# Three score tiles in flight, turned units and value products sharing two banks, and an earlier load of the second pair

### What is the reference?

```python
q_bits = (np.einsum('bhsd,dk->bhsk', q, proj) > 0)          # 2 x 8 heads, 768 x 64, 6 bits
k_bits = (np.einsum('bhsd,dk->bhsk', k, proj) > 0)
mask = q_bucket[:, :, :, None] == k_bucket[:, :, None, :]
scores = scale * np.matmul(q, k.transpose(0, 1, 3, 2))
scores = np.where(mask, scores, -1000000000.0)
attn = np.exp(scores - np.max(scores, axis=-1, keepdims=True))
attn = attn / (np.sum(attn, axis=-1, keepdims=True) + 1e-09)
x = np.matmul(attn, v)                                      # -> 1536 tokens x 512
h = x @ w_in; g = s * np.maximum(h, 0.0)**2 + b; y = g @ w_out
# then: each token to its best of 8 experts, relu(y @ w1[e]) @ w2[e], times its gate
```

### What does the change do?

Three score banks, three `probs` tiles and three columns of `neg_max` are used by turns, so the scores of a tile wait for the exponential three tiles before. The two halves of a turned tile and the value products share banks 6 and 7; which half goes to which bank changes with each value product. TensorE puts the scores of tile t + 3 ahead of both halves of tile t. ScalarE copies both units in six of the twelve tiles, VectorE the second unit in the other six, and ScalarE's order around the value products is changed. A value product waits for the first unit of the tile just turned. The second pair takes its tiles head by head as the first does, its loads are issued sooner, and GpSimd places the masks of its first head ahead of the split of its second head. Values have one buffer in place of two. Parts of the diff that only rename counters or follow from these are left out.

```diff
@@ -29,8 +29,7 @@
 BIG = float(2.0**60)
 SCALE = HD**-0.5
-RING = 3
-
+BUFFERS = 3
 MASK_W = SEQ // 3
 PIECE = 1
...
@@ -38,16 +37,39 @@
 STRIP = 32
 STRIPS = 3
 GROUPS = (PAIRS + STRIPS - 1) // STRIPS
-PIECE_AT = {(0, 4): (1, 0), (0, 7): (1, 1), (0, 11): (1, 2), (1, 0): (1, 3), (1, 11): (1, 4), (2, 0): (1, 5),
-            (2, 11): (2, 0), (3, 0): (2, 1), (3, 11): (2, 2), (4, 0): (2, 3), (4, 11): (2, 4), (5, 0): (2, 5)}
+PIECE_AT = {(0, 7): (1, 0), (0, 10): (1, 1), (0, 11): (1, 2), (1, 0): (1, 3), (1, 1): (1, 4), (2, 0): (1, 5),
+            (2, 1): (2, 0), (3, 0): (2, 1), (3, 11): (2, 2), (4, 0): (2, 3), (4, 11): (2, 4), (5, 0): (2, 5)}
 MASK_TILES = (2, 3, 5, 6, 8, 9)
 MASK_UNITS = len(MASK_TILES)
-BACK_TILES = (1, 4, 7, 10)
-PV_STEPS = {7: (0, 0, 6), 1: (1, 0, 6)}
-FIRST_PV_STEPS = {10: (0, 0, 6)}
-SECOND_PV_STEPS = {7: (0, 0, 6), 2: (1, 0, 6)}
 BACK_PARTS = ((0, 2), (2, 3))
-OT_TILES = {11: 0, 5: 1}
+BACKS = CHUNKS_PER_PAIR * len(BACK_PARTS)
+EARLY = 2
+
+
+def back_tiles(prev_early):
+
+    return (4, 7, 10, 11) if prev_early else (1, 4, 7, 10)
+
+
+def value_step(c, early):
+
+    if c == 0:
+        return 10 if early else 7
+    return 2 if early else 1
+
+
+def acts_behind(tt, first, early, prev_early):
+
+    last = TILES_PER_PAIR
+    bursts = [(value_step(0, early), 0, 0)]
+    if not first:
+        bursts += [(value_step(1, prev_early), 1, 1), (value_step(0, prev_early) - last, 0, 1)]
+    for step, c, back in bursts:
+        if tt == step + 2:
+            return None, ()
+        if tt == step + 3:
+            return (c, back), (step + 1, step + 2)
+    return None, () if first and tt == 0 else (tt - 1,)
 TOK = BATCH * SEQ
 TT = TOK // P
...
@@ -167,10 +201,10 @@
         qb = [[sb(f"qb{b}{z}", [P, SEQ], F32R) for z in range(2)] for b in range(2)]
         ka = [[sb(f"ka{b}{z}", [P, SEQ], F32R) for z in range(2)] for b in range(2)]
         kb = [[sb(f"kb{b}{z}", [P, SEQ], F32R) for z in range(2)] for b in range(2)]
-        probs = [sb(f"probs{c}", [P, SEQ], F32) for c in range(2)]
+        probs = [sb(f"probs{c}", [P, SEQ], F32) for c in range(BUFFERS)]
         pt = [[sb(f"pt{c}{z}", [P, QT, CHUNK], F32) for z in range(2)] for c in range(CHUNKS_PER_PAIR)]
-        v_sb = [sb(f"v_sb{b}", [P, 2, QT, HD], F32) for b in range(2)]
-        neg_max = sb("neg_max", [P, 2], F32)
+        v_sb = sb("v_sb", [P, 2, QT, HD], F32)
+        neg_max = sb("neg_max", [P, BUFFERS], F32)
         assert place[0] <= base + 207 * 1024, place[0] - base
...
@@ -294,14 +328,16 @@
         ps = ctx.enter_context(nc.psum_tensor("ps", [P, 8, 512], F32))
         banks = ps[:, :, :].rearrange("p b f -> p (b f)")
-        PV = 7
-
-        def score_bank(z):
-            return banks[:, 1024 * z:1024 * z + SEQ]
-
-        def beside(z, n):
-
-            return ps[:, 2 * z + 1, 256:256 + n]
+
+        def score_bank(s):
+            return banks[:, 1024 * s:1024 * s + SEQ]
+
+        def beside(s, n):
+
+            return ps[:, 2 * s + 1, 256:256 + n]
+
+        def value_bank(c):
+            return ps[:, 6 + c, 0:CHUNK]
         def yT_bank(c, t):
...
@@ -319,8 +355,11 @@
         def y2_bank(s):
             return 5 if s < 2 or s % 2 else 7
-        def unit(tt, h):
-            return ps[:, 4 + (2 * tt + h) % RING, 0:HALF]
+        def unit(tt, h, first, early, prev_early):
+
+            done = 0 if first else 1 + (tt > value_step(1, prev_early))
+            done += tt > value_step(0, early)
+            return ps[:, 6 + (h + done) % 2, 0:HALF]
         const_in = sem("const_in")
...
@@ -464,10 +504,10 @@
             def load_v(i):
-                if i >= 2:
-                    sp.wait_ge(pv_done, (i - 1) * CHUNKS_PER_PAIR)
+                if i >= 1:
+                    sp.wait_ge(pv_done, i * CHUNKS_PER_PAIR)
                 for z in range(2):
-                    sp.dma_start(v_sb[i % 2][:, z, :, :], v[i * 2 + z, :, :, :]).then_inc(v_in[i % 2], 16)
+                    sp.dma_start(v_sb[:, z, :, :], v[i * 2 + z, :, :, :]).then_inc(v_in, 16)
             for c in (1, 0):
                 load_pairs(c, 0)
...
@@ -477,25 +517,30 @@
                     load_pairs(c, n)
             load_half(1)
             load_v(0)
-            for g in range(1, GROUPS):
+
+            def load_group(g):
+
                 for c in range(2):
                     for n in range(STRIPS * g, min(STRIPS * g + STRIPS, PAIRS)):
                         load_pairs(c, n)
+
+            sp.wait_ge(first_qa, 4)
+            load_head(1, 0)
+            load_group(1)
+            sp.wait_ge(qk_split, SECOND_SPLITS)
+            load_head(1, 1)
+            load_group(2)
             for dst, src in ((tri_sb[:, :], tri), (sb_sb[:, :], sb_rows), (wg_sb[:, :, :], w_gate),
                              (mid_sb[:, :, :], mod_id), (mb_sb[:, :, :], mod_bias)):
                 sp.dma_start(dst, src).then_inc(late_in, 16)
-            sp.wait_ge(first_qa, 4)
-            load_head(1, 0)
-            sp.wait_ge(qk_split, SECOND_SPLITS)
-            load_head(1, 1)
-            load_v(1)
             for i in range(2, PAIRS):
                 for z in range(2):
                     sp.wait_ge(qk_split, split_before(i - 1, z) + 6)
                     load_head(i, z)
-                load_v(i)
+                load_v(i - 1)
+            load_v(PAIRS - 1)
             def load_quarter(q, first):
...
@@ -633,7 +678,10 @@
             split_first()
             split_second()
-            for i in range(1, PAIRS):
+            for z in range(2):
+                split_qk(1, z)
+                place_masks(1, z)
+            for i in range(2, PAIRS):
                 for z in range(2):
                     split_qk(i, z)
                 for z in range(2):
...
@@ -744,72 +792,71 @@
             for u in range(3):
                 first_q_rows(1, u, q_rows1)
-            def exp(i, tt, first):
-                z = tt % 2
+            def exp(i, tt, first, early):
+                s = tt % BUFFERS
                 act.wait_ge(max_done, i * TILES_PER_PAIR + (tt + 1))
-                if tt >= 2:
-                    act.wait_ge(units_done, tile_unit(i, tt - 2, 1) + 1)
+                if tt >= BUFFERS:
+                    act.wait_ge(units_done, tile_unit(i, tt - BUFFERS, 1) + 1)
                 elif not first:
-                    act.wait_ge(units_done, tile_unit(i - 1, tt + TILES_PER_PAIR - 2, 1) + 1)
-                c, head, j = head_tile(tt, first)
+                    act.wait_ge(units_done, tile_unit(i - 1, tt + TILES_PER_PAIR - BUFFERS, 1) + 1)
+                c, head, j = head_tile(tt, early)
                 r = CHUNK_TILES * head + j % CHUNK_TILES
-                nc.scalar.activation(probs[z][:, :], score_bank(z), ACT.Exp, bias=neg_max[:, z:z + 1],
+                nc.scalar.activation(probs[s][:, :], score_bank(s), ACT.Exp, bias=neg_max[:, s:s + 1],
                                      accum_out=row_sum[:, c, r, 0:1]).then_inc(exp_done, 1)
-            def keep_unit(i, tt, first):
-
-                c, z, j = head_tile(tt, first)
-                if tt % TILES_PER_CHUNK == 0 and not first:
+            def keep_units(i, tt, first, early, prev_early):
+
+                c, z, j = head_tile(tt, early)
+                if j % CHUNK_TILES == 0 and z == 0 and not first:
                     act.wait_ge(pv_done, i * CHUNKS_PER_PAIR + (c - 1))
                 q = P * (j % CHUNK_TILES)
-                act.wait_ge(units_done, tile_unit(i, tt, 0) + 1)
-                nc.scalar.activation(pt[c][z][:, 0:3, q:q + P], unit(tt, 0).rearrange("p (k q) -> p k q", k=3),
-                                     ACT.Copy).then_inc(units_kept[0], 1)
+                for h in range(2 if tt in MASK_TILES else 1):
+                    act.wait_ge(units_done, tile_unit(i, tt, h) + 1)
+                    nc.scalar.activation(pt[c][z][:, 3 * h:3 * h + 3, q:q + P],
+                                         unit(tt, h, first, early, prev_early).rearrange("p (k q) -> p k q", k=3),
+                                         ACT.Copy).then_inc(units_kept, 1)
             def keep_oT(i, c, first):
                 act.wait_ge(pv_done, i * CHUNKS_PER_PAIR + (c + 1))
                 if not first:
-                    act.wait_ge(x_done, i * len(BACK_TILES) + (2 * c - 2))
-                nc.scalar.activation(oT[c][:, :], ps[:, PV, 0:CHUNK], ACT.Copy).then_inc(oT_done, 1)
+                    act.wait_ge(x_done, i * BACKS + (2 * c - 2))
+                nc.scalar.activation(oT[c][:, :], value_bank(c), ACT.Copy).then_inc(oT_done, 1)
             def round_x_cols(c, k):
                 nc.scalar.activation(xt_hi[c][:, k, :], x_cols[:, k, 512 * c:512 * c + 512],
                                      ACT.Copy).then_inc(xt_hi_done, 1)
-            def pair(i, first, second, last):
+            def pair(i, first, early, prev_early, earlier, last):
                 for tt in range(TILES_PER_PAIR):
-                    exp(i, tt, first)
-                    if second and tt == 0:
```

(231 more changed lines are left out.)

3 lines of the change are left out of this document (1 added, 2 removed).

### Where does the old version spend its time?

How to read it: one execution, slowest core, us unless ns; L and a number is a source line. 1 busy time by engine, 2 the same in 40 slices (tenths; PEclk the granted TensorE clock), 3 DMA queues, 4 the chain that set the end, 5 groups by cost and what they waited for, 6 DMA issues and landing times.

```text
span 718.6 us, 10761 instructions
## 1 busy us (share of the span) xinstructions
PE 683.9 (95%) x3646; PEld 523.2 (73%) x3646; DVE 389.2 (54%) x709; ACT 284.9 (40%) x532; POOL 238.8 (33%) x236
## 2 busy tenths in 40 slices
PE   7849999999999999999999999999999999999995
PEld 3626666666666767888888888888886688888884
DVE  6816766777667756648555634663377711144110
ACT  5705655666556743421222212223145232344221
POOL 4485557365575502007003500630000221112121
PEclk9969999999999999999999999999999999999998
DMA  9832130330303300001100300001135460101011
GB/s 300 238 89 74 37 110 20 93 103 9 111 25 116 117 2 0 1 0 60 59 0 1 116 0 0 0 1 59 58 119 190 136 231 31 58 31 46 30 60 48
DMA packets 22223, 49.93 MB, mean 69 GB/s; under 512 B 3288, under 2 KB 5720, under 8 KB 22168
## 3 DMA queue, kind: packets, MB, share of 16 engines
q1 hardware_dynamic: 19184, 41.07, 17.8%
q0 software_dynamic: 2480, 7.87, 3.3%
q10 hardware_dynamic: 504, 0.29, 0.1%
HBM read 42.92 MB, written 6.55 MB: 69 GB/s over the span
## 4 chain that ended last, share of the span: by engine, by line
PE 81%; DVE 6%; issue 3%; POOL 2%; SPq 2%; DMA 2%; ACT 2%; ACTq 0%; POOLq 0%; DVEq 0%
PE ps L1574 9%; PE ps L1535 7%; PE ps L1676 6%; PE ps L1678 6%; PE ps L1714 6%; PE ps L1677 6%; PE ps L1715 6%; PE ps L1716 6%; PE ps L1559 4%; PE ps L1774 3%; PE ps L1776 3%; PE ps L1775 3%; DVE neg_max L1055 3%; PE ps L1809 3%; PE ps L1807 3%
## 5 line engine op out<-in xcount | busy, mean ns | idle before, releaser
L757 ACT ACTIVATE probs<-ps,neg_max 128x768 f32<-128x768 f32 x96 | 86.5, 901 | 36.3 <-DVE neg_max L1055 35.6
L824 ACT ACTIVATE relu<-ps 128x512 f32<-128x512 f32 x48 | 28.7, 598 | 166.3 <-PE ps L1678 166.3
L1055 DVE TENSOR_REDUCE neg_max<-ps 128x1 f32<-128x768 f32 x96 | 91.0, 948 | 0.4 <-PE ps L1535 0.4
L1559 PE MATMUL ps<-cst,probs 128*128 128x128 f32 x576 | 80.1, 275 | 0.3 <-ACT probs L757 0.3
L1535 PE MATMUL ps<-ka,qa 128*128 128x512 f32 x192 | 59.0, 388 | 20.7 <-POOL kb L576 12.3
L1676 PE MATMUL ps<-xt_hi,wi_hi 128*128 128x512 f32 x192 | 75.7, 394 | 0.9 <-issue 0.9
L1252 DVE TENSOR_TENSOR sq<-relu 128x512 f32<-128x512 f32 x48 | 36.4, 759 | 71.3 <-ACT relu L824 70.9
L768 ACT ACTIVATE pt<-ps 128x384 f32<-128x384 f32 x96 | 46.5, 485 | 71.4 <-PE ps L1559 70.8
L1714 PE MATMUL ps<-wo_hi,g_hi 128*128 128x512 f32 x192 | 74.8, 390 | 0.0
L1678 PE MATMUL ps<-xt_hi,wi_lo 128*128 128x512 f32 x192 | 74.8, 390 | 0.0
L1716 PE MATMUL ps<-wo_hi,g_lo 128*128 128x512 f32 x192 | 74.7, 389 | 0.0
(11 more groups left out here) (204 smaller groups left out, 1303.7 us busy)
## 6 DMA issues: line engine op xcount, KB each, us to landing
w_raw<-w SPq DMA_DIRECT2D x16, 512.0 KB, 7.2
raw_q<-qT SPq DMA_DIRECT2D x30, 192.0 KB, 3.9
raw_k<-kT SPq DMA_DIRECT2D x29, 192.0 KB, 3.6
wi_raw<-w_in SPq DMA_DIRECT2D x4, 1024.0 KB, 5.1
wo_raw<-w_out SPq DMA_DIRECT2D x4, 1024.0 KB, 5.2
pair_raw<-kT SPq DMA_DIRECT2D x8, 384.0 KB, 10.5
pair_raw<-qT SPq DMA_DIRECT2D x8, 384.0 KB, 9.0
v_sb<-v SPq DMA_DIRECT2D x16, 192.0 KB, 2.5
```

Of the source, the lines that this page charges most:

```text
L757: nc.scalar.activation(probs[z][:, :], score_bank(z), ACT.Exp, bias=neg_max[:, z:z + 1], accum_out=row_sum[:, c, r, 0:1]).then_inc(exp_don ...
L1055: nc.vector.tensor_reduce(neg_max[:, z:z + 1], score_bank(z), AX, ALU.max, negate=True).then_inc(max_done, 1)
L1559: last_mm = nc.tensor.transpose(unit(tt, h)[:, P * u:P * u + P], probs[tt % 2][:, P * kt:P * kt + P], ident)
```

### What were the times without the change?

| what | before |
|---|---|
| time, median of 3 runs (range) | 722.54 us (721.97 to 725.13) |
| profiled execution: its time / span | 720.45 us / 718.6 us |
| busy TensorE, VectorE, ScalarE, GpSimd | 683.9, 389.2, 284.9, 238.8 us |
| attention, from the first exponential to the last | 13.4 to 260.8 us |
| value products (L1574) | first 50.6 us, last 271.9 us |

### What was expected?

The prediction took an early wait of TensorE for GpSimd and, in the steady stage, the two-buffer ring of scores, maximum and exponential as the bounds. 722.5 - 12.5 - 9 = 701 us, range 693 to 710.

### What happened to the run time?

Run time went down by 2.6%.

| what | before | after |
|---|---|---|
| time, median (range) | 723.11 us, 4 runs (721.97 to 725.13) | 703.59 us, 4 runs (703.51 to 706.79) |
| ratio, 95% interval | | 0.974 (0.970 to 0.977) |
| profiled execution: time / span | 720.45 / 718.6 us | 703.51 / 701.7 us |
| first burst of value products starts (L1574, after L1646) | 50.6 us | 38.2 us |
| third pair's first burst | 104.5 us | 91.9 us |

The table splits the 16.9 us between the two spans. At the third pair's first value product the kernel after leads by 12.7 us. Most of the gain lies in the first three of the forty slices that the page shows.

The account below looks back on a forecast made before the run.

Parts of the forecast that it names:

- Filling the hole: Second pair's start: most of TensorE's 12.32 us wait for GpSimd goes, with the slow matmuls behind it; counted as 12.5 us.
- the load and GpSimd's order: Second pair's start: earlier load and first head's masks before second head's split spare GpSimd some 14 us before first scores.
- The slow matmuls behind the hole: TensorE behind the early wait: matmuls of 0.98 us against 0.62 us speed up, counted within the 12.5 us.
- The later pairs: Steady stage: 1.5 us left to win per pair, about 9 us over the six later pairs.
- the ring of scores, maximum and exponential: Steady stage: over two buffers it makes the missing 4 us per pair; a third buffer takes it off.
- floor of 26.0 us: Steady stage: TensorE's own work per pair, 12 x 1.49 + 2 x 4.03 = 26.0 us, against 30 us taken.
- The give-back: Steady stage: ScalarE's added copies and value products waiting for a unit copy give back 2.5 us per pair.
- Its part from the banks: Steady stage: every value product waits for the just-turned tile's first unit copy, behind an exponential; part of the 2.5 us.
- six more copies on ScalarE: Steady stage: six more unit copies of 0.48 us per pair on ScalarE, a cost within the 2.5 us.
- The way to a slower kernel that was named: Steady stage: copy behind the exponential and two-bank hand-over make ScalarE the pace, 32.5 us per pair, about 730 us; chance 0.03.
- the start: Hole near the start, at the second pair: its filling was forecast to save 12.5 us.
- the ring: Steady stage: third score buffer less what is given back, forecast to save about 9 us over six later pairs.

### Why the prediction came out in its range, and which term was mis-sized

The main cause of the gain is that the hole near the start was filled. In the kernel before, TensorE waited 12.32 us for GpSimd's last mask rows of the second pair. With only the start changed and the old ring, the kernel took 707.04 us against 722.41 for the kernel before; with only the ring changed (three tiles in flight, units and value products in two shared banks, copies split anew), 720.73 us. The whole change took 703.59 us.

- Filling the hole was put at 12.5 us, with GpSimd 14 us earlier. Right in mechanism and nearly in size: GpSimd's mask rows for the first head are done 15.3 us earlier (31.2 against 46.5). With the start alone changed, the third pair's first value product starts 14.5 us earlier (90.1 against 104.5), and the profiled span is 13.3 us shorter (718.6 to 705.3); where the other 1.2 us go, behind the attention, wasn't looked into. The medians differ by 15.4 us; the profiled execution of the kernel before was some 2 us quicker than its median, and where the slower executions lose those 2 us stays open. The prediction's reason had two parts, the load and GpSimd's order, and both were needed: the earlier load alone left a wait of 6.21 us and took 714.85 us.
- The slow matmuls behind the hole were named too (0.98 us against 0.62), but the 12.5 us hardly hold anything for them. They are there: for 4.2 us behind the wait the granted clock was 0.50, the level of 1.2 GHz, and from 33 to 50 us it is 1.00 after. By my estimate half of these 4.2 us was lost, and 12.3 and 2.1 us give the 14.5 us measured at the third pair. The Trainium skill, "TensorE: Matmul & The Clock Gate", section "What's actually happening", says that a clock gate sets the array to 1.2 GHz after idling; the trace agrees, with 12.3 us idle and a clock of 0.50 behind it.
- The later pairs were forecast to win 1.5 us each, 9 us over six pairs. This is the term that was mis-sized. They won 3.2 us over five pairs, 0.64 us each, and 1.5 us in the last half pair: 4.7 us in all.
- Within it, the third score tile was said to take off the ring of scores, maximum and exponential, worth the 4 us between 30 and a floor of 26.0 us, TensorE's own work. Both ends were off. A pair took 29.6 us before (148.1 us for five), and TensorE's matmuls filled 28.4 of them by the profile, so some 1.2 us stood open to be won (roughly, as the ends of matmuls are modelled). The floor had taken every tile at 1.49 us from start to start, from a single tile; after, in one pair (184 to 207 us), the starts of tiles with no idle matmul time shown between them lie 1.36 to 1.76 us apart, 1.58 us on average. With two tiles in flight, VectorE's copy one tile behind and all else as after, a pair takes 30.7 us; with three it takes 29.0. On top of the shared banks the third tile is worth 1.7 us, not 4.
- The give-back was put at 2.5 us per pair and measured at 1.1, with two tiles in flight (29.6 before, 30.7 with the shared banks and the new split of the copies); with three it may be another size. Its part from the banks is there: after, weight loads of value products wait 6.7 us for ScalarE's copy in the steady stage, 0.6 us each, and matmuls wait 2.9 us. Its other part, six more copies on ScalarE, was wrong in sign: with these copies back on VectorE the kernel was slower, 708.05 us, and by 2.7 to 3.5 us at the same granted clock. A value product can't start before the unit in its bank is copied, or it would overwrite it; for this, matmuls stand still up to 0.50 us at a product of the steady stage. The Trainium skill, "PSUM — Partial Sum Buffer", section "PSUM bank collisions raise a hardware error", says besides that a matmul into a bank and quadrant which another engine reads at the same time raises an error. No run here tried it without the wait.
- The floor of 26.0 us also left out the hash products of later pairs. Between the first value products of the sixth and seventh pair, where there is none, a pair went from 29.57 to 28.27 us, a gain of 1.3, close to the forecast. Between those of the fourth and fifth, with two hash products, it went from 29.93 to 29.67. Before, the two hash products added only 0.4 us, for they took the place of waits: TensorE's idle time was 1.6 us in the stretch without them and 1.0 us in the one with them. After, it is 0.8 us in both, and they add 1.4 us. Between those of the third and fourth pair, where the change moved one of two hash products out, it went from 29.95 to 29.07. The hash products don't explain all: between the first value products of the seventh and eighth pair there is none either, and the pair went only from 28.71 to 28.27 us, with a wait of 1.01 us for ScalarE's unit copy at its end.
- At the start the ring costs something, where the forecast had nothing: with the whole change, the third pair's first value product comes 1.8 us later than with the start alone changed (91.9 against 90.1), and the very first 2.3 us later. A wait of 1.31 us of a turning for VectorE's copy, in the first pair at 20.3 us, is a part of it; the rest wasn't taken apart. Nor did a run try the moved hash products or the single buffer of values by themselves.
- The way to a slower kernel that was named, ScalarE and the two banks becoming the pace at 32.5 us per pair, didn't happen with three tiles in flight: a pair takes 29.0 us. That such a hand-over can become the pace is shown by VectorE: with two tiles in flight and its copy queued behind the maximum of scores just made, the kernel took 790.6 us.

So 701 us was forecast and 703.6 measured partly by luck, as two errors of opposite sign met. In spans the start was put 0.8 us too low (12.5 against 13.3) and the ring 5.4 us too high (9 against 3.6, from 705.3 to 701.7). In medians the start was 2.9 us too low (12.5 against 15.4) and the ring 5.5 too high (9 against 3.5).

### What carries over to other kernels?

Look for the one long wait near the start before counting small ones in the steady stage: here a single 12.3 us gap held four fifths of the gain, and it had two causes in series, a load behind less urgent loads and an engine that prepared a later head ahead of what was needed next. A deeper ring gains only what the busiest engine's idle time in that stage leaves (here some 1.2 us of 29.6 per pair, where 4 were forecast), and work that used to hide in the old waits comes back to the surface, so read that idle time from the trace, and price the engine's work with all its side products and not from one tile. When the depth of a ring changes, the order of each engine's list must change with it: the same two-tile ring cost 790.6 or 715.8 us by the place of one copy.

### What did the runs show of the hardware beside?

A gap of TensorE of 6.2 us was enough to bring the clock down, and halving the gap didn't shorten the slow stretch behind it. Three traces have such a gap, with much the same work behind it. Behind a gap of 14.6 us (the ring alone changed) the granted clock stayed at 0.50 for 3.3 us, behind 12.3 us (the kernel before) for 4.2 us, and behind 6.2 us (the earlier load alone) for 5.3 us. These are one trace each, so they don't show that a shorter gap makes a longer slow stretch. They show that what the slow clock costs wasn't in proportion to the gap, and that it went only with the whole gap: with no gap at that place, in the kernel after, the clock is 1.00 from 33 to 50 us.
